# First feed-forward block: the low part of the w_down half of weight tiles 4 to 15 made on GpSimd, that of the w_in half on VectorE

## The edit

From tile 4 on, VectorE's `split_lo` covers only the 384 w_in columns, and GpSimd makes the low part of the 384 w_down columns in a new `split_down_lo`, with a semaphore of its own. Two calls go into each of GpSimd's units 4 to 9: one behind `k_times_u`, one behind `tail`. `up` waits for VectorE's part, `down` for GpSimd's, and the loads into a stage slot for both. Tiles 0 to 3 stay as they were.

```diff
+        down_lo_made = sem("down_lo_made")
         def after_split(eng, i):
             eng.wait_ge(w_lo_made, i + 1)
+            after(eng, down_lo_made, i - EARLY + 1)
...
-        def split_lo(eng, i):
-            eng.wait_ge(w_hi_made, i + 1)
-            source, hi, lo = weight_parts(i)
-            eng.tensor_tensor(lo, source, hi.bitcast(F32), ALU.subtract).then_inc(w_lo_made, 1)
+        def split_lo(i):
+            nc.vector.wait_ge(w_hi_made, i + 1)
+            n = W1 if i < EARLY else DM
+            source, hi, lo = (x[:, 0:n] for x in weight_parts(i))
+            nc.vector.tensor_tensor(lo, source, hi.bitcast(F32), ALU.subtract).then_inc(w_lo_made, 1)
+
+        def split_down_lo(i):
+            nc.gpsimd.wait_ge(w_hi_made, i + 1)
+            source, hi, lo = (x[:, DM:W1] for x in weight_parts(i))
+            nc.gpsimd.tensor_tensor(lo, source, hi.bitcast(F32), ALU.subtract).then_inc(down_lo_made, 1)
...
             for e in range(UNITS, ALL):            # GpSimd
                 k_times_u(e)
+                if 2 * e - UNITS < N1:
+                    split_down_lo(2 * e - UNITS)
                 times_r(e)
                 if e < LEAVING:
                     tail(e)
+                if 2 * e - UNITS < N1:
+                    split_down_lo(2 * e - UNITS + 1)
                 set_diagonal(e)
...
                 if n == 0:                          # TensorE, up(n, f)
-                    after_split(pe, f)
+                    pe.wait_ge(w_lo_made, f + 1)
...
                 pe.wait_ge(g_hi_done, n * N1 + f + 1)   # TensorE, down(n, f)
+                if n == 0:
+                    after(pe, down_lo_made, f - EARLY + 1)
```

More of the change, by code:

```diff
@@ L272, in attention_ffn_kernel @@
         stage_loaded = [sem(f"stage_loaded{i}") for i in range(STAGES)]
-        w_hi_made, w_lo_made = sem("w_hi_made"), sem("w_lo_made")
+        w_hi_made, w_lo_made, down_lo_made = sem("w_hi_made"), sem("w_lo_made"), sem("down_lo_made")
         k_turned, r_turned = sem("k_turned"), sem("r_turned")
@@ L1524, in layer1 @@
                     for i in split_beside(n, f):
-                        split_lo(nc.vector, i)
+                        split_lo(i)
             def make_diagonals(e, signal):
@@ L1553, in _ @@
             mask(3)
-            split_lo(nc.vector, 0)
+            split_lo(0)
             for e in FIRST_X:
                 (x_lo if e < 2 else first_x_lo)(e)
-            split_lo(nc.vector, 1)
+            split_lo(1)
             keep_state(2)
-            split_lo(nc.vector, 2)
+            split_lo(2)
             keep_state(3)
@@ L1562, in _ @@
             square_lo(0, 0)
-            split_lo(nc.vector, 3)
+            split_lo(3)
             square(0, 1)
```

## The program it belongs to

```python
# 1. linear attention with a decayed state: batch 4, 8 heads, 768 steps, head size 48
cur = k_t v_t^T * u;  y_t = r_t (state + cur);  state = w * state + k_t v_t^T
x = y.transpose(0, 2, 1, 3).reshape(3072, 384)
# 2. squared-ReLU feed-forward, d_ff 2048   (w_out of this layer is w_down in the kernel)
h = x @ moe_w_in;  r = maximum(h, 0);  x = (r * r) @ moe_w_out
# 3. product feed-forward, d_ff 1536
out = ((x @ w_a) * (x @ w_b)) @ w_out
```

## Baseline

| what | value |
|---|---|
| time, median of 3 (lowest to highest) | 889.35 us (889.15 to 890.18) |
| the profiled execution: its own time / its span | 890.83 us / 889.1 us |
| TensorE clock granted | full in all 40 slices |
| TensorE matmul busy | 880.8 us, 99% |
| VectorE busy | 545.6 us, 61% |
| ScalarE busy | 364.2 us, 41% |
| GpSimd busy | 270.5 us, 30% |

### Its profile

How to read it: one execution, slowest core, us unless ns; L and a number is a source line. 1 busy time by engine, 2 the same in 40 slices (tenths; PEclk the granted TensorE clock), 3 DMA queues, 4 the chain that set the end, 5 groups by cost and what they waited for, 6 DMA issues and landing times.

```text
span 889.1 us, 16971 instructions
## 1 busy us (share of the span) xinstructions
PE 880.8 (99%) x6848; PEld 754.1 (85%) x6848; DVE 545.6 (61%) x748; ACT 364.2 (41%) x593; POOL 270.5 (30%) x304
## 2 busy tenths in 40 slices
PE   8999999999999999999999999999999999999998
PEld 7788888888888888888888888998888999888998
DVE  8678656555555555433645687764778765677532
ACT  4534333333233333334434554344454344455332
POOL 7356322223222231020003444342253332342041
PEclk9999999999999999999999999999999999999999
DMA  9987536635355241023005121125122023120013
GB/s 153 183 147 145 95 48 126 95 69 94 53 82 104 29 72 55 1 72 124 1 1 178 54 71 45 36 63 178 54 72 63 19 65 105 54 71 22 14 46 81
DMA packets 184028, 67.57 MB, mean 76 GB/s; under 512 B 148493, under 2 KB 182414, under 8 KB 183950
## 3 DMA queue, kind: packets, MB, share of 16 engines
q1 hardware_dynamic: 176496, 61.18, 31.2%
q10 hardware_dynamic: 7454, 5.31, 2.5%
HBM read 52.69 MB, written 9.44 MB: 70 GB/s over the span
## 4 chain that ended last, share of the span: by engine, by line
PE 96%; DVE 1%; POOL 1%; issue 1%; ACT 0%; ACTq 0%; DMA 0%; DVEq 0%; POOLq 0%
PE banks L856 21%; PE banks L988 10%; PE banks L986 10%; PE banks L987 10%; PE banks L883 8%; PE banks L884 7%; PE banks L887 7%; PE banks L1034 6%; PE banks L1040 6%; PE banks L1035 6%; PE banks L774 1%; PE banks L750 1%; PE banks L787 1%; PE banks L720 1%; PE banks L797 1%
## 5 line engine op out<-in xcount | busy, mean ns | idle before, releaser
L856 PE MATMUL banks<-xT,weights 128*128 128x512 f32 x864 | 211.7, 390 | 0.8 <-DVE weights L412 0.8
L856 PEld LDWEIGHTS banks<-xT,weights 128*128 128x128 f32 x864 | 161.8, 188 | 34.8 <-DVE weights L412 1.3
L1574 DVE TENSOR_TENSOR partial<-banks,partial 128x512 f32<-128x512 f32 x144 | 98.5, 690 | 77.7 <-PE banks L988 77.3
L1239 ACT ACTIVATE partial<-banks 128x512 f32<-128x512 f32 x144 | 86.2, 599 | 132.7 <-PE banks L988 129.0
L1436 DVE TENSOR_TENSOR g_lo<-banks,g_hi 128x512 fp32r<-128x512 f32 x94 | 65.0, 692 | 115.1 <-ACT g_hi L1100 115.0
L1100 ACT ACTIVATE g_hi<-banks 128x512 fp32r<-128x512 f32 x94 | 56.4, 600 | 147.6 <-PE banks L887 108.3
L883 PE MATMUL banks<-g_hi,weights 128*128 128x512 f32 x288 | 114.8, 399 | 0.0
L884 PE MATMUL banks<-g_hi,weights 128*128 128x512 f32 x288 | 112.2, 390 | 0.0
L986 PE MATMUL banks<-x_parts,factor_slots 128*128 128x512 f32 x264 | 102.7, 389 | 0.0
L988 PE MATMUL banks<-x_parts,factor_slots 128*128 128x512 f32 x264 | 102.7, 389 | 0.0
L987 PE MATMUL banks<-x_parts,factor_slots 128*128 128x512 f32 x264 | 102.7, 389 | 0.0
(11 more groups left out here) (146 smaller groups left out, 1461.4 us busy)
## 6 DMA issues: line engine op xcount, KB each, us to landing
stage<-in_moe_w_a SPq DMA_DIRECT2D x18, 384.0 KB, 3.3
stage<-in_moe_w_b SPq DMA_DIRECT2D x18, 384.0 KB, 3.2
out_raws<-in_moe_w_out SPq DMA_DIRECT2D x36, 192.0 KB, 2.4
rkv<-in_v SPq DMA_DIRECT2D x24, 192.0 KB, 4.4
x_dram<-stage SPq DMA_DIRECT2D x6, 768.0 KB, 3.5
xT<-x_dram SPq DMA_DIRECT2D x6, 768.0 KB, 5.9
xT<-y_pad SPq DMA_DIRECT2D x22, 144.0 KB, 2.8
stage<-in_moe_w_out ACTq DMA_DIRECT2D x13, 192.0 KB, 3.8
```

Source lines behind the costliest of these rows:

```text
L856: return nc.tensor.matmul(hid[f % 2][:, :], w_part(kt), xT[:, q, x_part, kt, :], start=start, stop=stop)
L1239: nc.scalar.activation(partial[:, q % 2, to, :], round_banks[q % 2][at][:, :], ACT.Copy)\
L1574: nc.vector.tensor_tensor(part, round_banks[q % 2][at][:, :], part, ALU.add).then_inc(summed, 1)
```

## Forecast, written ahead of the run

The prediction took TensorE to bound the kernel where the change acts. From 889.35 us it subtracted 0.6 us at up(4), with GpSimd's added work at nothing, giving 888.75 us, range 888.0 to 889.8.

## Measured

Change in run time: +0.41%.

The changed kernel took 893.51 us (median of 6 runs, 892.92 to 895.55) beside 890.11 us (median of 6, 889.15 to 891.60) for the kernel before. The ratio is 1.0041, with a 95% interval of 1.0030 to 1.0051: slower by 0.4%; the medians are 3.4 us apart. The profiled execution took 893.66 us, its span is 891.9 us, 2.8 us more than that of before.

A forecast was written before the change was run, and what follows sets the result against it.

The forecast's parts named there:

- Two of them fit in the 5.65 and 3.11 us in which it waits.: GpSimd, block 0: two of its twelve added pieces fit in its waits for the diagonals of units 4 and 5.
- TensorE bounds the kernel there: Block 0: TensorE idle 0.83 us between 30 and 50 us, none in the ten microseconds from 50 on.
- VectorE's other time being off the path: Block 0: apart from tile 4's split, taking half of twelve splits from VectorE is worth nothing by itself.
- The gain of 0.6 us at up(4): At up(4): halving tile 4's 1.41 us split lets it start some 0.7 us sooner; 0.6 left for stretching by GpSimd.
- The base: The time of the kernel before, from which the gain was subtracted: 889.35 us.
- The way to the other side: Block 0: GpSimd's diagonals late, TensorE waits four or five times, 0.4 us each, 890.5 us; chance of over 0.2% slower 0.13.

## Looking back

### Why the prediction was wrong

The prediction was 888.75 us, a gain of 0.6 us, with a range up to 889.8 us; measured was a loss of 0.4%, a median of 893.51 us against 890.11.

**The main cause.** A split is the subtraction that makes the low part of a weight tile. The change put a split that depends on nothing near between GpSimd's k*u (`k_times_u`) and its times r (`times_r`). Before, times r waited for k*u and left some 0.14 us free, in which a waiting subtraction of VectorE got its turn. Now GpSimd ran k*u and the three operations behind it without a gap, twice in block 0 (units 5 and 9), and VectorE's split of 384 columns, 0.55 us when alone, took 3.66 and 3.91 us. TensorE stood 1.69 and 1.21 us for what VectorE had still to do. With the gaps put back by waits, and all the added work left on GpSimd, the kernel took 890.61 us, ratio 1.0008 (0.9995 to 1.0021); with the two splits alone given back to VectorE it took 890.33 us, ratio 1.0006 (0.9997 to 1.0015). With the gap closed in the kernel before, by changing the order of three operations and adding no work, it took 897.15 us, ratio 1.0078 (1.0061 to 1.0094), and VectorE's split at that place 3.94 us.

The Trainium skill, SBUF — State Buffer, "Who interferes with whom", says that a VectorE instruction with two SBUF inputs contends with a GpSimd instruction that reads SBUF, that the port pair which they share is an exclusive lock, and that the order of issue decides who blocks. The trace agrees on which operations suffer: an operation with one PSUM input took its usual 0.68 us beside GpSimd. It shows more than one instruction's wait: the split began during k*u and stood through the three operations behind it too.

What decides whether VectorE gets its turn where two of GpSimd's operations follow without a gap stays open. In the kernel before, units 6 to 8, it got one between times r and the tail, with no gap in the records (start us, us, line):

```profile
59.09 1.01 POOL L629 TENSOR_TENSOR rku<-rku,rkv 128x384 f32<-128x384 f32 x1
60.06 1.73 POOL L634 TENSOR_TENSOR k_tail<-rkv,tail_pow 128x384 f32<-128x384 f32 x1
```

```profile
59.37 1.55 DVE L412 TENSOR_TENSOR weights<-stage,weights 128x768 fp32r<-128x768 f32 x1
```

The split ended 0.82 us behind times r, and the tail was stretched. So the runs show that a gap was enough, and that the rows without one at units 5 and 9 cost the time; they do not show that a gap is always needed.

**"Two of them fit in the 5.65 and 3.11 us in which it waits."** This is the step that failed. The prediction put the twelve pieces on GpSimd at nothing, because GpSimd was idle for 5.65 and 3.11 us while it waited for the diagonals of units 4 and 5. Idle time on GpSimd does hold the added work. What counted was the order in which it ran: which of GpSimd's operations now follow one another without a wait. The split of tile 6 did not go into an idle time; it went between two neighbours whose gap VectorE needed, and the term put at nothing was 1.69 + 1.21 us of TensorE's waiting in the trace.

**TensorE bounds the kernel there.** Right. Between 30 and 110 us it has no gaps but those named, so what VectorE is late by goes into the time. VectorE's other time being off the path was right only within its slack: the mask ahead of 50.65 us was done 0.4 us early before. The sum went like this in the two traces: TensorE reached the transposes ahead of unit 4's scores 1.33 us earlier (41.45 against 42.78 us; 0.18 us of it was there at 35.32 against 35.50 us, ahead of the first moved split), was 0.51 us late at those of unit 5 (51.16 against 50.65), 2.04 us late at the up product behind the second long split (96.48 against 94.44), 2.47 us late two up products on (105.07 against 102.60), and the span ended 2.8 us longer. By the medians the loss is 3.4 us; the traced execution of the kernel before, 890.83 us, was 0.7 us above its median. The traced execution of the changed kernel had a mean granted clock of 1.000 and a span of 891.9 us; the slowest of the other five had 0.998 and 893.8 us. That its clock fell behind a gap, as it did behind a gap of 2.39 us in the kernel with the three operations reordered, fits, but was not traced.

**The gain of 0.6 us at up(4).** Up(4), the product with tile 4's w_in half, stood 0.83 us for the split of that tile, and the prediction let half the columns free it half of 1.41 us sooner. The mechanism was right, the size was not. A split of 768 columns alone takes 0.96 us and one of 384 columns 0.55 us, so halving saves 0.4 us; the rest of the 1.41 us was waiting, for the split ended 0.82 us behind GpSimd's tail operation, which ran until 39.70 us. The gap also hangs on when loads land: before, k*u of unit 4 waited for a load of k, ran from 33.28 us, and tile 3's split, started 0.13 us behind it, took 1.70 us; in the changed kernel's trace k*u began at 31.74 us, tile 3's split took 0.95 us and tile 4's began 0.92 us sooner. The gap stands in both traces with whole splits (0.83 us, and 0.90 us in the kernel with the three operations reordered), and in none of the four with half splits. In the times no gain shows: the kernel with both halves on VectorE took 891.13 us, ratio 1.0016 (1.0006 to 1.0026), and neither the one with the waits nor the one with two splits given back was measurably faster than the kernel before. Why is open.

**The base.** The prediction subtracted from 889.35 us, the median of three runs. Six runs gave 890.11 us and 27 more 890.14, so the base was 0.8 us low, and the upper end of the range, 889.8 us, lies below the time of the kernel before itself.

**The way to the other side.** It named late diagonals and four or five waits of 0.4 us, 890.5 us in all. Late diagonals cost nothing: those of units 4 and 5 were set earlier than before (43.51 and 53.64 us, before at 45.35 and 53.96), those of units 6 to 9 later by 0.54, 0.53, 1.09 and 2.47 us, when TensorE itself was 0.5 to 2.5 us late, and TensorE waited for none of them. The loss was two long waits, and it came from VectorE's own splits.

### What to carry to other kernels

Before giving GpSimd work beside a busy VectorE, look for the places where GpSimd waits for its own results: such a gap of 0.1 us let a VectorE operation with two SBUF inputs in, and independent work moved into it made VectorE stand for the whole row. If GpSimd must run several independent operations, a wait for its own last result between them costs it about 0.1 us each and saved some 3 us here. Of an operation that was held up, a smaller piece saves only what it takes when alone, not a share of the time with the wait in it. A gap of less than 1 us seen in one execution is to be looked for in a second one before it is counted on.

### What the runs showed of the hardware

- A VectorE subtraction of 384 columns, both inputs in SBUF, that began inside a row of GpSimd operations ended 0.42 and 0.41 us behind the end of the row, after 3.66 and 3.91 us; one of 768 columns 0.81 us behind it, after 3.94 us.
- A gap of 0.08 us between two GpSimd operations let it through: it then took 1.03 us.
- When VectorE had got in, GpSimd was the one that was stretched: times r took 1.55 us instead of 1.01.
- Not every boundary without a gap kept VectorE out: in the kernel before, a split that began 0.28 us into times r (59.09 to 60.10 us) was done at 60.92 us, and the tail that started at 60.06 us took 1.73 us instead of 1.02.
- Behind a gap of 2.39 us TensorE's granted clock fell to 0.73, 0.50 and 0.91 in three stretches of 2 us, and nine matmuls took 3.89 us instead of 2.31. Behind gaps of 1.69 and 1.21 us the traced clock stayed at 1.00.
